# Attention, top-1 experts and dense experts on one core: vector constants made early, row table ahead of the last weight split, two row buffers

## The diff under test

Duo numbers are those in which a step is due.

- **VectorE constants.** `starts` (a 27-element `tensor_scalar`, L1306, and L1307) and `fixed` and one `memset` of `jumps` go out of duos 75 to 78. What depends on nothing is made in `share()`, in duo 18; L1307 and the two steps of `reaches` go into duo 75, and the last raises the new semaphore `reach_made`.
- **`gate_sum`.** The addition of 1e-9 (L1230, `tensor_scalar` 128x5) goes: `exp_l` has a ninth column that holds 1e-9, and the sum runs over nine.
- **The choice of the first experts** (batch 1). `choose` goes from duo 55 to 54; `exchange`, `name_places`, `name_first` are all in duo 58 (before: 56, 57, 58); the two count steps in duo 59 (before: 59, 60).
- **GpSimd** waits for `reach_made` ahead of its second split. `load_hi`: piece 0 after pair 12, pieces 1 and 2 after pair 14, piece 3 after pair 15 (before: one after each of 12 to 15). The second expert's pieces: one before the last scatter and three after tile 2's rows have landed (before: two and two).
- **SyncE**: the first raw load in pair 13 (before: 12), the second in pair 14.
- **VectorE, tables**: `row_table` comes ahead of `relu_high(1)` and the weight split L1378; `copy_y(1)` goes behind `relu_high(2)` and `xt_low(3)`.
- **Row buffers**: tile 3's rows go into buffer 1 and are loaded with tile 2's, right behind them; tile 4's are loaded when tile 2 has been turned.
- **TensorE**: `down(1)` half 0 goes behind `turn_rows(2)`, and half 1 behind `up(2)` and `turn_rows(3)`.

```diff
@@ the tables of steps
-        HI_AFTER = {12: 0, 13: 1, 14: 2, 15: 3}
+        HI_AFTER = {12: (0,), 14: (1, 2), 15: (3,)}
-        RAW_AFTER = NP - 4
+        RAW_AFTER = NP - 3
         def x_buffer(i):
-            return 1 if second_early(i) else 0
+            return 1 if isinstance(i, int) and i in (1, EARLY + 1) else 0
@@ GpSimd
             scatter(B - 2)
+            pool.wait_ge(reach_made, 1)
             split(0, 0, 1, TOP1_ORDER[1])
             pool.wait_ge(scores_ready, DUOS - QT)
             split(0, 0, 2, TOP1_ORDER[2])
             pool.wait_ge(logits_summed, B)
-            for i in range(2):
-                load_hi(1, second, i, TOP1_ORDER[i])
+            load_hi(1, second, 0, TOP1_ORDER[0])
             scatter(B - 1)
             pool.wait_ge(xrows_in, 16)
-            for i in range(2, CHUNKS):
+            for i in range(1, CHUNKS):
                 load_hi(1, second, i, TOP1_ORDER[i])
@@ ScalarE
-            load_rows(EARLY, (scattered, 16 * RT))
-            xt_high(EARLY, True)
+            act.wait_ge(scattered, 16 * RT)
+            load_rows(EARLY, xrows_in)
+            load_rows(EARLY + 1, fourth_in)
+            xt_high(EARLY, EARLY + 2)
...
-            xt_high(EARLY + 1, True)
+            xt_high(EARLY + 1, None)
@@ VectorE, share() in duo 18
+                link(v.memset(exp_l[:, :, E1:E1 + 1], 1e-9))
+                link(v.tensor_scalar(tt[:, 3, :], i_row, float(P), None, ALU.mult))
+                link(v.memset(unit, 1.0))
+                link(v.memset(lep[:, :, 0], 1.0))
+                link(v.memset(jump, 0.0))
@@ VectorE, gate_sum
-                link(v.tensor_reduce(z_, exp_l[:], AX.X, ALU.add))
-                link(v.tensor_scalar(z1_, z_, 1e-9, None, ALU.add))
+                link(v.tensor_reduce(z1_, exp_l[:], AX.X, ALU.add))
@@ VectorE, the duos of the steps
-            CHOICE = {10: most_rows, 11: choose, 12: exchange, 13: name_places, 14: name_first, 15: exchange_counts,
-                      16: exchange_rows}
-            AHEAD = {10: miss, 11: jumps, 12: starts, 13: reaches, 14: fixed}
+            CHOICE = {10: (most_rows, choose), 14: (exchange, name_places, name_first), 15: (exchange_counts, exchange_rows)}
+            AHEAD = {10: (miss,), 11: (jumps, reaches)}
@@ VectorE, behind h_low(0)
-            dve.wait_ge(split_done, CHUNKS - 1)
-            ...
-            v.tensor_tensor(Wl[0][:, TOP1_ORDER[CHUNKS - 1], :], ...).then_inc(split_done, 1)
+            dve.wait_ge(reach_made, 1)
             link(v.tensor_tensor(full, cum_in[0:1, :, 0]...))
...
-            relu_high(1)
...
             v.tensor_copy(tab_r[:], tt[:, 0, :]).then_inc(row_table, 1)
+            relu_high(1)
+            dve.wait_ge(split_done, CHUNKS - 1)
+            ...
+            v.tensor_tensor(Wl[0][:, TOP1_ORDER[CHUNKS - 1], :], ...).then_inc(split_done, 1)
...
-            copy_y(1)
             relu_high(EARLY)
             xt_low(EARLY + 1)
+            copy_y(1)
             h_low(EARLY)
@@ TensorE
             down(0, [1])
+            turn_rows(EARLY)
             down(1, [0])
-            turn_rows(EARLY)
-            down(1, [1])
             pe.wait_ge(tile_tables, 1)
             total = tiles_total(pe)
             up(EARLY)
             turn_rows(EARLY + 1)
+            down(1, [1])
             turn_h(EARLY)
```

More of the change, by code:

```diff
@@ L163, in build @@
         where_ = place("token_row", [P, QT, E1], F32, rt)
-        small = place("route_small", [P, 6, QT], F32, rt)
+        small = place("route_small", [P, 5, QT], F32, rt)
         t8 = place("table_by_expert", [1, 13, E1], F32, rt)
@@ L282, in build @@
         chosen = sem("chosen")
+        reach_made = sem("reach_made")
         row_table = sem("row_table")
@@ L634, in _ @@
                 if n in HI_AFTER:
-                    load_hi(0, first, HI_AFTER[n], TOP1_ORDER[HI_AFTER[n]])
+                    for i in HI_AFTER[n]:
+                        load_hi(0, first, i, TOP1_ORDER[i])
                 if n in SCATTER_AFTER:
@@ L897, in y_row, with load_rows @@
                 return act.value_load(tab_c[0:1, bass.ds(i, 1)], min_val=0, max_val=N)
[L899 removed]
+            def load_rows(i, done):
                 at = x_row(i)
[L901 to L903 removed]
+                act.dma_start(xr_sb[:, x_buffer(i), :], xs_dram[bass.ds(at, P), 0:D]).then_inc(done, 16)
             def move_aux(i):
@@ L915, in xt_high @@
                 act.wait_ge(xt_turned, i + 1)
-                if load:
-                    load_rows(i + 1)
+                if load is not None:
+                    load_rows(load, xrows_in)
                 a.copy(xh_sb[:].rearrange("p c t -> p (c t)"), ps[:, 4, :]).then_inc(xt_hi, 1)
@@ L938, in tile @@
                 if x_next:
-                    xt_high(i + 1, load)
+                    xt_high(i + 1, i + 2 if load else None)
                 for n in rounds:
@@ L1190, in _ @@
             over_t = lambda ap: ap.unsqueeze(1).broadcast_to([P, QT, E1])
-            top_, ix_, z_, z1_, gate_, at_ = (small[:, i, :] for i in range(6))
+            top_, ix_, z1_, gate_, at_ = (small[:, i, :] for i in range(5))
+            top8, id8, past8, shift8, first8, gap8 = (chose[:, i:i + 1] for i in range(6))
+            cnt_, til_, end_, cend_, cst_, rest_, some, upto, next_, ends, unit, jump, delta = (t8[:, i, :] for i in range(13))
+            e_row, i_row = iota8[0:1, :], iota_t[0:1, :]
+            by_tile = lambda ap: ap.unsqueeze(1).broadcast_to([1, TILES, E1])
+            nt = N // P
             def share():
@@ L1255, in put @@
                 link(v.tensor_copy(cum_in[:, :, 0], cum[:, :, QT]))
-            top8, id8, past8, shift8, first8, gap8 = (chose[:, i:i + 1] for i in range(6))
-            cnt_, til_, end_, cend_, cst_, rest_, some, upto, next_, ends, unit, jump, delta = (t8[:, i, :] for i in range(13))
-            e_row, i_row = iota8[0:1, :], iota_t[0:1, :]
-            by_tile = lambda ap: ap.unsqueeze(1).broadcast_to([1, TILES, E1])
-            nt = N // P
             def most_rows(b):
@@ L1348, in _ @@
                         step(b)
-                for after, step in CHOICE.items():
+                for after, steps in CHOICE.items():
                     if 1 in batch_due(j, after):
-                        step(1)
-                for after, step in AHEAD.items():
+                        for step in steps:
+                            step(1)
+                for after, steps in AHEAD.items():
                     if B - 2 in batch_due(j, after):
-                        step(B - 2)
+                        for step in steps:
+                            step(B - 2)
                 if j == SHARE_AT:
@@ L1402, in _ @@
             v.tensor_copy(tab_r[:], tt[:, 0, :]).then_inc(row_table, 1)
+            relu_high(1)
+            dve.wait_ge(split_done, CHUNKS - 1)
+            dve.wait_ge(hi_in[CHUNKS - 1], 16)
+            dve.wait_ge(raw_in[1], 16 * 2)
+            v.tensor_tensor(Wl[0][:, TOP1_ORDER[CHUNKS - 1], :], raw[:, 1, :],
+                            Wh[0][:, TOP1_ORDER[CHUNKS - 1], :].bitcast(F32), ALU.subtract).then_inc(split_done, 1)
             link(v.tensor_tensor(cnt_, cum_in[0:1, :, 0], base_row[0:1, :], ALU.subtract))
```

27 lines of the change are left out of this document (11 added, 16 removed).

## What the kernel has to compute

```python
def _attn_ref(q, k, v):                       # B,H,S,D = 4,8,576,64, window 128
    scores = scale * np.matmul(q, k.transpose(0, 1, 3, 2))
    mask = (rel >= 0) & (rel < window)        # rel = query position - key position
    scores = np.where(mask, scores + bias[None], -1e9)     # bias = -slope_h * |rel|
    ...                                       # softmax over keys
    return np.matmul(attn, v)

def _moe_ref(x, w_gate, w1, w2):              # N,D,E,F = 2304,512,8,1024
    logits = x @ w_gate
    expert_idx = np.argmax(logits, axis=1)    # one expert for each token
    ...                                       # softmax of logits, gate_w = its share
    for e in range(E):
        xe = x[expert_idx == e]
        out[mask] = gate_w[mask, None] * (np.maximum(xe @ w1[e], 0) @ w2[e])

def _moe2_ref(x, domain_probs, w1, w2):       # 4 dense experts, every token in each
    out += p[:, e:e + 1] * (np.maximum(x @ w1[e], 0) @ w2[e])
```

## The kernel as it stood

| | |
|---|---|
| time, median of 3 runs | 1235.32 us (1233.99 to 1241.29) |
| the profiled execution, time | 1235.88 us |
| its span, first to last instruction | 1234.3 us, 18903 instructions |
| TensorE busy | 1200.8 us, 97% |
| TensorE weight loads busy | 1057.9 us, 86% |
| VectorE busy | 748.7 us, 61% |
| GpSimd busy | 794.7 us, 64% |
| ScalarE busy | 419.5 us, 34% |
| mean granted TensorE clock | 0.987 of full |
| chain that ended last | 91% TensorE, 5% VectorE, 2% DMA |

### Profiler output for the unedited kernel

One profiled execution on the slowest core, in us unless ns is written; L12 is line 12 of the kernel. 1 busy time (PEld: TensorE's weight loads), 2 busy tenths in 40 slices (PEclk: granted clock), 3 DMA queues, 4 the chain that ended last, 5 costly groups with the idle time before them and its releaser, 6 DMA issues.

```text
span 1234.3 us, 18903 instructions
## 1 busy us (share of the span) xinstructions
PE 1200.8 (97%) x6446; PEld 1057.9 (86%) x6447; DVE 748.7 (61%) x1607; ACT 419.5 (34%) x766; POOL 794.7 (64%) x523
## 2 busy tenths in 40 slices
PE   8999997999999998999999999999999999999997
PEld 7888776788888887999999999999999999999996
DVE  7798887422222228666666666666666666666664
ACT  5665442111111124333333333333333333333330
POOL 5565564576666666666857867568568676666662
PEclk9999888999999999999999999999999999999999
DMA  7854765788888913212121121311211221111101
GB/s 282 278 193 187 285 237 180 285 290 321 318 315 314 347 72 104 77 68 86 50 95 68 69 103 69 105 66 61 80 66 70 85 102 69 68 69 69 68 35 52
DMA packets 46634, 177.78 MB, mean 144 GB/s; under 512 B 9312, under 2 KB 15584, under 8 KB 30176
## 3 DMA queue, kind: packets, MB, share of 16 engines
q1 hardware_dynamic: 29680, 121.57, 27.4%
q0 software_dynamic: 7520, 43.07, 9.4%
q10 hardware_dynamic: 9360, 12.17, 2.9%
HBM read 157.51 MB, written 19.36 MB: 143 GB/s over the span
## 4 chain that ended last, share of the span: by engine, by line
PE 91%; DVE 5%; DMA 2%; POOL 1%; issue 0%; SPq 0%; ACT 0%; ACTq 0%; POOLq 0%; DVEq 0%
PE ps L1820 32%; PE ps L1763 28%; PE ps L1680 9%; PE ps L1664 9%; PE ps L1587 4%; PE ps L1570 2%; DMA qk_raw<-q_k_turned 2%; PE ps L1691 1%; PE ps L1558 1%; PE ps L1559 1%; PE ps L1601 1%; DVE table_by_tile L1306 1%; DVE scores_probs L1134 1%; PE ps L1619 1%; DMA x_rows<-x_by_expert 1%; DVE qk_split L1096 1%
## 5 line engine op out<-in xcount | busy, mean ns | idle before, releaser
L1513 DVE SCALAR_TENSOR_TENSOR out_sums<-ps,share_token,out_sums 128x512 f32<-128x512 f32 x270 | 202.4, 749 | 134.6 <-PE ps L1820 133.4
L1763 PE MATMUL ps<-x_hi,w_hi 128*128 128x384 f32 x672 | 224.9, 335 | 3.8 <-DVE sum_u L1475 2.5
L1820 PE MATMUL ps<-w_hi,h_hi 128*128 128x512 f32 x576 | 226.7, 394 | 0.0
L1820 PE MATMUL ps<-w_hi,h_lo 128*128 128x512 f32 x576 | 226.3, 393 | 0.0
L1820 PE MATMUL ps<-w_lo,h_hi 128*128 128x512 f32 x576 | 225.9, 392 | 0.0
L1763 PE MATMUL ps<-x_lo,w_hi 128*128 128x384 f32 x672 | 224.9, 335 | 0.0
L1763 PE MATMUL ps<-x_hi,w_lo 128*128 128x384 f32 x672 | 224.8, 335 | 0.0
L741 POOL TENSOR_TENSOR w_lo<-w_raw,w_hi 128x1024 fp32r<-128x1024 f32 x48 | 115.2, 2401 | 163.7 <-ACT w_hi L1002 163.6
L621 POOL TENSOR_TENSOR w_split<-w_raw,w_split 128x2048 fp32r<-128x2048 f32 x31 | 142.3, 4597 | 63.8 <-DMA w_split<-weights 41.8
L1029 ACT ACTIVATE h_hi<-ps 128x384 fp32r<-128x384 f32 x192 | 90.4, 492 | 210.0 <-DVE ps L1482 155.9
L736 POOL TENSOR_TENSOR w_lo<-w_raw,w_hi 128x1024 fp32r<-128x1024 f32 x48 | 116.0, 2416 | 55.1 <-ACT w_hi L1013 55.0
(11 more groups left out here) (229 smaller groups left out, 1952.5 us busy)
## 6 DMA issues: line engine op xcount, KB each, us to landing
w_raw<-weights SPq DMA_DIRECT2D x80, 1024.0 KB, 4.7
w_split<-weights POOLq DMA_DIRECT2D x32, 1024.0 KB, 8.5
qk_raw<-q_k_turned SPq DMA_DIRECT2D x16, 1152.0 KB, 7.0
v_one<-v_ones SPq DMA_DIRECT2D x16, 365.0 KB, 3.4
y_sorted<-y ACTq DMA_DIRECT2D x20, 256.0 KB, 2.8
x_rows<-x_by_expert ACTq DMA_DIRECT2D x19, 256.0 KB, 4.0
v_t<-v_turned SPq DMA_DIRECT2D x16, 288.0 KB, 7.2
x_by_expert<-zeros SPq DMA_DIRECT2D x16, 260.0 KB, 7.5
```

What stands on the lines that cost most here:

```text
L1513: v.scalar_tensor_tensor(out=a_, in0=ps[:, 4 + t % 3, :], scalar=share_, in1=a_, op0=ALU.mult, op1=ALU.add).then_inc(acc_done, 1)
L1763: last = mm(ps[:, bank, 0:HALF_T], wt[:, w, c * P:(c + 1) * P], xt[:, c, x, :], start=(k == 0), stop=(k == 3 * KC - 1))
L1820: last = mm(ps[:, 4 + t % 3, :], ht[:, f, t * P:(t + 1) * P], wt[:, f, :], start=(k == 0), stop=(k == n - 1))
```

## On the chip

The kernel now needs 1.4% less time.

The changed kernel takes **1220.84 us** (median; 1218.56 to 1221.98), the kernel before 1237.96 in the same comparison (1233.99 to 1241.29). The ratio is 0.9861, 95% interval 0.9821 to 0.9900: faster by 1.4%, with the interval reaching from 1.0 to 1.8%. The forecast was 1217.4 in a range of 1210.5 to 1227. The two profiled executions differ less, in span 1234.3 - 1220.4 = 13.9 us, where the sum had said 18.55; the changed kernel's was the slowest of its four. Those 4.6 us are what the experiments have to find.

A forecast was written before the change was run, and what follows sets the result against it. TensorE, busy for 97% of the span, was taken as the bound, so only its idle or slow time could be won. 9.0 + 4.76 + 3.79 + 1.0 = 18.55 us off 1235.9 gave 1217.4, range 1210.5 to 1227.

The forecast's parts named there:

- third stall and the clock behind it: Duos 74 to 79: moving the held 27-element VectorE work wins 5.80 us plus 3.2 at low clock, 9.0.
- first stall: Duos 57 to 62: TensorE loses 5.76 us waiting for masks; 1.0 left standing, 4.76 won.
- second stall: Duos 70 to 75: TensorE loses 7.39 us; hold moves to duo 69, 3.6 left standing, 3.79 won.
- tables, tiles 2 and 3, up to `up(4)`: Tile stage: second row buffer removes waits of 2.41 us, new waits for rows and low part remain; 1.0 won.
- tile 4 and later: Everything from tile 4 on is TensorE-bound and only moves along; no gain or loss.
- The walk behind it: Duos 70 to 73, behind the hold at duo 69: `scores` waits for masks 1.7, 1.8 and 1.4 us late, 4.9 together.
- rival 2: Behind duo 69 the clock falls again after three waits; price 4.7 us, time 1222; chance 0.17.
- Loads cost nothing: GpSimd and SyncE loads in attention: weight pieces and raw weights arrive one pair later, at no cost.
- rival 4: Loads become the bound at pairs 14 and 15: 6.4 us lost once gives 1224, twice 1230; chance 0.16.
- Rival 5: Slower: second expert's weights come late for `up(3)`, with 2.5 us of room; 18 us late cancels the gain; chance 0.04.
- the best case: Hold at duo 69 absent or absorbed, all bounds at their best: 1235.9 - 24.6 = 1211.3 us.

The follow-up runs named there:

- experiment 1: Changed kernel plus one 27-element instruction in VectorE's duo 78, beside GpSimd's two splits: `tensor_scalar` (span 1228.8 us), then `tensor_reduce` (span 1223.0 us), one execution each.
- experiment 6: Changed kernel, first with the second expert's weight pieces loaded two and two (1221.86 us), second with its tile stage put back whole (1222.55 us).
- Experiment 3: Changed kernel with raw weights and rounded pieces loaded at the old pairs in attention: 1230.18 us, ratio 0.9930.
- experiment 2: Kernel before, with only the table constants moved to duo 18, the rest of that step into duo 75, and GpSimd's wait for it: 1227.01 us, ratio 0.9921.
- experiment 7: Changed kernel, second expert's pieces reordered: first, one of three moved from behind tile 2's rows to ahead of them (1219.67 us); second, all three (1220.76 us).
- experiments 4: Changed kernel with `gate_sum` in two instructions again, `tensor_reduce` then a `tensor_scalar` adding 1e-9: 1220.24 us in one execution.
- `tensor_reduce` kernel: Changed kernel with a `tensor_reduce` of a 27-element row added in VectorE's duo 78, beside GpSimd's two splits: span 1223.0 us, one execution.

## Afterwards

### Why the prediction was right, and where it wasn't

The verdict (faster by over 1%) held, though the interval ends at just 1.0%; so did the mechanism of the three stalls, and the median lies inside the range. By its own terms, in the two profiled executions:

| term | said | measured |
|---|---|---|
| third stall and the clock behind it | 9.0 | 6.30 + 2.24 = 8.5 |
| first stall | 4.76 | 5.76 - 1.08 + 0.73 = 5.4 |
| second stall | 3.79 | 17.83 - 13.84 = 4.0 |
| tables, tiles 2 and 3, up to `up(4)` | 1.0 | 47.80 - 47.04 = 0.8 |
| tile 4 and later | 0 | -0.8 - 4.05 = -4.8 |
| sum | 18.55 | 13.9 |

- *Third stall*: right by its mechanism; experiment 1 shows it from both sides. That the size fits within half a us is partly luck: the duos gave 6.30 for 5.80, the low clock behind them 2.24 for 3.2.
- *First stall*: the size of what is left was right (1.0 said, 1.08 measured), its cause wasn't. I had expected late masks. What was late at `scores(65)` is the low part of q and k: GpSimd's `split_qk(13)` stands behind a weight load and two scatters and ends at 143.95. The 0.73 in the table is what duos 65 to 70 took less (10.91 for 11.64; 0.30 of it a wait for `v_t`, the rest not followed up).
- *Second stall*: the hold moved to duo 69 with the length said (3.81 for 3.7). The walk behind it had three waits for masks of 1.4 to 1.8 us; there was one, of 1.50, at an instruction that the walk had left out: `gate_v`, which may not write over the rank products until VectorE's `read_ranks`, queued behind `gate_share`, has read them. The sum came out near by luck of two errors: two waits less, and a granted clock of 0.68 from 160 to 165. That is the mechanism of rival 2 at a fifth of its price: with the same wait and the clock at 1.00 these duos took 12.93 us in experiment 6's first kernel, 0.9 less than here, for 4.7.
- *Tables and tiles*: both waits came as described, 1.12 for the rows and 0.59 for the low part, in place of 0.71 and 1.70.
- *Loads cost nothing*: true of the attention stage as changed, but a mis-stated step. Experiment 3 shows them as worth 9 us: rival 4 is what the kernel would have done without them, and experiment 2 did.
- **The step that failed** is the last sentence of the sum, that everything from tile 4 on is TensorE-bound and only moves along. TensorE reached that place 17.7 us earlier, the weights only 15.1. GpSimd's stream of splits and loads had been just in time in the kernel before. The same split there, and the first matmul that reads it:

```profile
383.39 4.62 POOL L621 TENSOR_TENSOR w_split<-w_raw,w_split 128x2048 fp32r<-128x2048 f32 x1
388.47 0.61 PE L1664 MATMUL ps<-w_split,x_t_hi 128*128 x2
```

It ended at 388.01: 0.46 us of room. With TensorE 18 us earlier and three pieces in place of two behind the rows, the DMA engines are full from 209 on, raw loads come late, and GpSimd falls 2.5 us behind its old distance from tile 2's loads (15.7 for 13.2). Two pieces behind the rows, as before, were not enough to undo it (experiment 6); one was (experiment 7). Rival 5 looked at just these loads, but priced them by the first tile that needs them (2.5 us of room) and not by the tightest of the chain that starts there. A second, small piece of the same backlog: VectorE's `copy_y` at 236.21 waited 7.39 us for a store of y rows issued at 223.83, and TensorE 0.58 us for what follows; with its tile that is the 0.8 in the table, and it too is gone in experiment 7.
- *The range*: its ends don't follow from the terms named. Rival 4 once with rival 2 beside it is 1224 + 4.7 = 1228.7, not 1227, and the best case was 1211.3, not 1210.5. The result lies far from both.

How much of the medians' difference this is can't be said as exactly: the executions of one kernel spread over 3.4 us (the changed one) to 7.6 us (experiment 7's first).

### What to carry to other kernels

When a change takes idle time out of the bound engine, look at what the other engines and the DMA did in that idle time: a stream that was just in time has less of it now, and the bill may come a hundred us later, at the tightest link and not at the first. Order tiny VectorE work by its kind, reduces and PSUM reads beside GpSimd's long instructions, `tensor_scalar`, casts and two-input operations away from them, and ask which instruction inherits the hold. Compare kernels whose clock may or may not fall by many executions, since one profile can hide 4 us of gain.

### What was not expected of the hardware

- Whether the clock falls isn't settled by the length of the wait. The same 1.5 us at the same `gate_v` left duos 70 to 75 at 12.91 to 12.95 us (clock 1.00) in experiments 4, 6 (both kernels) and 7's second kernel, and at 13.81, 13.84 and 15.41 in 7's first kernel, the changed kernel and the `tensor_reduce` kernel. Two waits of 0.6 us and less were followed by 15 us at a mean of 0.66 in one kernel and by none in another. The 2.17 us near 373 were followed by 0.50; 2.50 us at the same place by a low clock in the `tensor_reduce` kernel (the tile took 16.67) and by 1.00 in experiment 6's first kernel, as were the 2.27 us at 228.71 in its second. So this lists what was seen and gives no rule for when it falls. Behind the waits of 3.87 us and more it was low in each of these traces that I read.
- A raw load of 1 MB that took at most 5.6 us where the DMA engines moved 335 and then 210 GB/s took 8.0 where they moved 408 to 429; a store of 256 KB took 12.4 us from issue to landing in the same stretch.
- A reduce out of SBUF, 0.16 us beside a GpSimd instruction of 9.03 us, against 6.96 us for a `tensor_scalar` on the same row. The Trainium skill, SBUF — State Buffer, Who interferes with whom, says that on this chip a `tensor_reduce` never contends for the shared port pair; the one run agrees.
